# Group results written at every token by TensorE, with the local results accumulated on top, for pairs 0 to 3

## What was changed

For pairs 0 to 3 `spread_group_results` multiplies the group probabilities, each column read four times by a broadcast, so that the group result stands at each of the 576 tokens in the banks of the local results; `results` then accumulates the local products on top (`start=False`), and ScalarE copies the sum to `xT` (`copy_results`) where VectorE added it before (`add_scales`). `gprT` is laid out by head, so that the columns of one head lie together. The orders of loads, of GpSimd, ScalarE, VectorE and TensorE in the front are rewritten, four of its `keep_busy` matmuls go, and the scores of pair 4 move behind the results of pair 3. Pairs 4 to 15 keep the old path, with their waits counted anew.

```diff
--- before.py
+++ after.py
@@ -210,7 +210,7 @@
         pr = [place(f"pr{n}", [P, 2, SLOTS, KEYS]) for n in range(2)]
         gpr = [place(f"gpr{n}", [P, G // GQ, G]) for n in range(2)]
         prT = place("prT", [P, 6, P])
-        gprT = place("gprT", [P, 2, G // GQ, 2 * GQ])
+        gprT = place("gprT", [P, 2, 2, G])
         goT = place("goT", [P, G])
 
 
@@ -438,10 +438,10 @@
             load_in1(1)
             load_in1(2)
             load_vblk(2)
+            load_v4(3)
+            load_vblk(3)
+            load_in1(3)
             load_qk(4)
-            load_v4(3)
-            load_in1(3)
-            load_vblk(3)
             sp.dma_start(gs[:], g_ln).then_inc(g_loaded, DMA)
             load_v4(4)
             load_out1(0)
@@ -643,28 +643,28 @@
             nc.gpsimd.memset(minus_half[:], -0.5).then_inc(consts_set, 1)
 
             sum_q(0)
+            pool.wait_ge(q_summed, 2)
+            sum_v(0)
             sum_q(1)
             pool.wait_ge(q_summed, 4)
-            sum_v(0)
             group_probs(0)
             sum_q(2)
             sum_k(2)
+            sum_v(1)
             group_probs(1)
-            sum_v(1)
             sum_q(3)
-            pool.wait_ge(q_summed, 8)
+            sum_k(3)
             group_probs(2)
-            sum_k(3)
             sum_v(2)
             split_quarter(0, 0)
-            sum_q(4)
-            sum_k(4)
             group_probs(3)
             sum_v(3)
             split_quarter(0, 1)
+            sum_q(4)
+            sum_k(4)
             split_quarter(0, 2)
+            split_quarter(0, 3)
             sum_v(4)
-            split_quarter(0, 3)
 
             for t in range(TILES):
                 i = pair_of(t)
@@ -746,14 +746,23 @@
                 elif x == 2:
                     dst, src = prT[0:KEYS, 4:6, :], bank[0:KEYS, 0:2 * P].rearrange("p (m q) -> p m q", q=P)
                 else:
-                    dst = gprT[0:GC, x // 2, :, :]
-                    src = bank[0:GC, 0:2 * G].rearrange("p (c q) -> p c q", q=2 * GQ)
+                    dst = gprT[0:GC, x // 2, :, :].rearrange("p h (m r) -> p m h r", r=GQ)
+                    src = bank[0:GC, 0:2 * G].rearrange("p (m h r) -> p m h r", h=2, r=GQ)
                 nc.scalar.activation(dst, src, ACT.Copy).then_inc(prT_copied, 1)
 
             def copy_group_out(i):
                 act.wait_ge(gout_ready, i + 1)
                 need(act, out_added, 3 * i)
                 nc.scalar.activation(goT[:], o_ps_pair(i, 2, 0, G), ACT.Copy).then_inc(gout_copied, 1)
+
+            def copy_results(i):
+                act.wait_ge(out_ready, i + 1)
+                dst = pair_columns(i, 0, 4 * PIECE).rearrange("p (k b t) -> p k b t", b=2, t=PIECE)
+                for b in range(2):
+                    nc.scalar.activation(dst[:, :, b], o_ps_pair(i, b, 0, 2 * PIECE).rearrange("p (k t) -> p k t", k=2),
+                                         ACT.Copy).then_inc(out_added, 1)
+                nc.scalar.activation(pair_columns(i, 4 * PIECE, LAST), o_ps_pair(i, 0, 2 * PIECE, LAST),
+                                     ACT.Copy).then_inc(out_added, 1)
 
             def split_in1(c):
                 act.wait_ge(in1_loaded[c // 2], DMA)
@@ -857,36 +866,39 @@
             copy_probsT(0, 1)
             copy_probsT(0, 3)
             group_exp(1)
-            copy_group_out(0)
             split_in1(0)
             split_in1(1)
+            copy_results(0)
             copy_probsT(1, 0)
             copy_probsT(1, 2)
-            group_exp(2)
             copy_probsT(1, 1)
             copy_probsT(1, 3)
+            group_exp(2)
             local_exp(2)
-            copy_group_out(1)
             split_quarter(0, 0)
             split_in1(2)
-            for x in t_order(2):
-                copy_probsT(2, x)
+            copy_results(1)
+            copy_probsT(2, 1)
+            copy_probsT(2, 3)
             group_exp(3)
-            copy_group_out(2)
+            copy_probsT(2, 0)
+            copy_probsT(2, 2)
+            local_exp(3)
             split_quarter(0, 1)
             split_in1(3)
-            local_exp(3)
-            for c in range(4, 7):
-                split_in1(c)
+            copy_results(2)
             copy_probsT(3, 1)
             copy_probsT(3, 3)
             split_quarter(0, 2)
+            split_in1(4)
             copy_probsT(3, 0)
             copy_probsT(3, 2)
-            copy_group_out(3)
+            split_in1(5)
+            split_in1(6)
+            split_in1(7)
+            copy_results(3)
+            split_quarter(0, 3)
             local_exp(4)
-            split_in1(7)
-            split_quarter(0, 3)
             group_exp(4)
 
             for t in range(TILES):
@@ -1166,7 +1178,7 @@
 
             def add_scales(i):
                 dve.wait_ge(out_ready, i + 1)
-                dve.wait_ge(gout_copied, i + 1)
+                dve.wait_ge(gout_copied, i - FRONT + 1)
                 gn = BLK // 2
                 dst = pair_columns(i, 0, 4 * PIECE).rearrange("p (k b g r) -> p k b g r", b=2, g=gn, r=FACTOR)
                 coarse = goT[:, 0:4 * gn].rearrange("p (k b g) -> p k b g", b=2, g=gn)
@@ -1241,25 +1253,19 @@
             group_max(1)
             local_probs(1)
             group_sums(1)
-            add_scales(0)
+            split_in1(0)
             group_max(2)
-            split_in1(0)
+            split_in1(1)
             local_shift(2)
-            split_in1(1)
             probs(2)
-            add_scales(1)
             group_max(3)
+            local_shift(3)
             split_in1(2)
-            local_shift(3)
-            add_scales(2)
             probs(3)
+            for c in range(3, FC1):
+                split_in1(c)
             local_shift(4)
-            split_in1(3)
-            split_in1(4)
-            add_scales(3)
             group_max(4)
-            for c in range(5, FC1):
-                split_in1(c)
 
             for t in range(TILES):
                 i = pair_of(t)
@@ -1401,7 +1407,7 @@
                 n, was = i % 2, before_in_banks(i)
 
                 if i > FRONT:
-                    pe.wait_ge(gout_copied, i)
+                    pe.wait_ge(gout_copied, i - FRONT)
                 else:
                     need(pe, out_added, 3 * (was + 1))
                 for h in range(2 if i < BANDED else 0):
@@ -1425,7 +1431,7 @@
                 if i > FRONT:
                     pe.wait_ge(out_added, 3 * i)
                 else:
-                    need(pe, gout_copied, was + 1)
+                    need(pe, prT_copied, 4 * (was + 1))
                 for c in range(G // GQ):
                     last = nc.tensor.matmul(g_ps(i)[:, c, :], qgT[n][:, c, :], kgT[n][:], start=True, stop=True)
                 last.then_inc(gscores_ready, 1)
@@ -1457,17 +1463,42 @@
                                                    ident[0:2 * GQ, 0:2 * GQ])
                 last.then_inc(prT_ready, 1)
 
+            def spread_group_results(i, b):
+
+                n = i % 2
+                if b == 0:
+                    pe.wait_ge(v_summed, i + 1)
+                    pe.wait_ge(prT_copied, 4 * i + (2 if i > 1 else 4))
+                else:
+                    pe.wait_ge(prT_copied, 4 * i + 4)
+                gn = PIECE // FACTOR
+                for c in range(2):
+                    for h in range(2):
+                        half = slice(h * D, (h + 1) * D)
+                        probs = gprT[0:GC, c, h, :]
+                        some = probs[:, 0:4 * gn].rearrange("p (k b g) -> p k b g", b=2, g=gn)[:, :, b]
+                        last = nc.tensor.matmul(o_ps_pair(i, b, 0, 2 * PIECE)[half, :], vsums[n][0:GC, 2 * h + c, :],
+                                                some.unsqueeze(3).broadcast_to([GC, 2, gn, FACTOR]),
+                                                start=(c == 0), stop=False, skip_group_check=True)
+                        if b == 0:
+                            some = probs[:, 4 * gn:G].unsqueeze(2).broadcast_to([GC, LAST // FACTOR, FACTOR])
+                            nc.tensor.matmul(o_ps_pair(i, b, 2 * PIECE, LAST)[half, :], vsums[n][0:GC, 2 * h + c, :],
+                                             some, start=False, stop=False, skip_group_check=True)
+                if b == 1:
+                    last.then_inc(gout_ready, 1)
+
             def results(i):
                 n = i % 2
-                pe.wait_ge(v_summed, i + 1)
-                pe.wait_ge(prT_copied, 4 * i + (2 if i > 1 else 4))
-                for h in range(2):
+                if i >= FRONT:
+                    pe.wait_ge(v_summed, i + 1)
+                    pe.wait_ge(prT_copied, 4 * i + 2)
+                for h in range(2 if i >= FRONT else 0):
                     for c in range(2):
                         last = nc.tensor.matmul(o_ps_pair(i, 2, 0, G)[h * D:(h + 1) * D, :],
-                                                vsums[n][0:GC, 2 * h + c, :],
```

(32 more changed lines are left out.)

## What the kernel has to compute

```python
def sm_attn(qq, kk, vv):
    s = scale * np.matmul(qq, kk.transpose(0, 1, 3, 2))
    s = s - np.max(s, axis=-1, keepdims=True)
    a = np.exp(s)
    a = a / (np.sum(a, axis=-1, keepdims=True) + 1e-09)
    return np.matmul(a, vv)
out_d = sm_attn(q_d, k_d, v_d)               # q_d, k_d, v_d: means over 4 tokens
out_up = np.repeat(out_d, factor, axis=2)    # factor = 4
scores = scale * np.matmul(q, k.transpose(0, 1, 3, 2))
scores = np.where(np.abs(pos[:, None] - pos[None, :]) < factor, scores, -1e9)
...
out_local = np.matmul(attn, v)
return out_up + out_local
# then, on x of 2304 x 512:
h = x @ w_in                                 # 512 -> 1024
solu = h * softmax(h)
x2 = layer_norm(solu, g_ln) @ w_out          # 1024 -> 512
h = x2 @ w_in2                               # 512 -> 2048
out = (h * np.cos(h)) @ w_out2               # 2048 -> 512
```

## Baseline

| | |
|---|---|
| median of 3 runs | 683.69 us (682.97 to 684.0) |
| span of the profiled execution | 683.4 us |
| TensorE busy | 673.7 us (99%) |
| VectorE busy | 438.3 us (64%) |
| ScalarE busy | 405.2 us (59%) |
| GpSimd busy | 204.9 us (30%) |
| chain that ended last | 96% TensorE, 3% VectorE, 1% ScalarE |

### Its profile

The page is one execution under the profiler, slowest core; times in us unless marked ns, Lnnn a source line. Parts: engine busy times, 40 slices in busy tenths (PEclk is TensorE's granted clock), DMA queues, the critical chain, the costliest instruction groups (busy, mean ns, idle before and its releaser), DMA issues.

```text
span 683.4 us, 12796 instructions
## 1 busy us (share of the span) xinstructions
PE 673.7 (99%) x4767; PEld 598.9 (88%) x4767; DVE 438.3 (64%) x836; ACT 405.2 (59%) x857; POOL 204.9 (30%) x301
## 2 busy tenths in 40 slices
PE   7899999999999999999999999999999999999998
PEld 4678889889889899999899988999889998899986
DVE  6788887665662233358787879966665676555563
ACT  4668976555564756466566666654544766444544
POOL 5898854554523555402122231400000000000000
PEclk9999999999999999999999999999999999999999
DMA  8973422222000000536434445443222336322202
GB/s 278 276 226 129 140 91 78 77 76 77 26 1 1 1 1 1 185 139 226 176 138 166 179 155 211 129 179 109 108 108 107 119 128 242 142 110 107 108 2 92
DMA packets 20286, 82.78 MB, mean 121 GB/s; under 512 B 1920, under 2 KB 8064, under 8 KB 17152
## 3 DMA queue, kind: packets, MB, share of 16 engines
q1 hardware_dynamic: 20224, 81.96, 34.6%
HBM read 62.56 MB, written 19.40 MB: 120 GB/s over the span
## 4 chain that ended last, share of the span: by engine, by line
PE 96%; DVE 3%; issue 1%; ACT 1%; POOL 0%; ACTq 0%; POOLq 0%; DVEq 0%
PE ps L1683 29%; PE ps L1660 26%; PE ps L1546 15%; PE ps L1508 15%; PE ps L1528 2%; PE ps L1480 2%; PE ps L1430 1%; PE ps L1415 1%; PE ps L1466 1%; PE ps L1440 1%; PE ps L1455 1%; PE ps L1555 1%; DVE soft L1124 0%; PE ps L1444 0%; DVE xT L1175 0%
## 5 line engine op out<-in xcount | busy, mean ns | idle before, releaser
L1660 PE MATMUL ps<-y_parts,w_parts 128*128 128x384 f32 x1008 | 184.7, 336 | 0.0
L1660 PEld LDWEIGHTS ps<-y_parts,w_parts 128*128 128x128 f32 x1008 | 177.2, 188 | 3.8 <-ACT part L973 0.2
L1683 PE MATMUL ps<-wo,g_hi 128*128 128x512 f32 x576 | 178.2, 390 | 0.0
L1683 PEld LDWEIGHTS ps<-wo,g_hi 128*128 128x128 f32 x576 | 107.5, 188 | 20.6
L1683 PE MATMUL ps<-wo,g_lo 128*128 128x512 f32 x288 | 113.0, 392 | 0.0
L1318 DVE TENSOR_TENSOR h<-ps,part 128x384 f32<-128x384 f32 x72 | 40.0, 555 | 99.7 <-PE ps L1660 99.5
L1546 PE MATMUL ps<-ln_hi,w_split 128*128 128x384 f32 x384 | 103.3, 339 | 0.0
L973 ACT ACTIVATE part<-ps 128x384 f32<-128x384 f32 x72 | 35.2, 489 | 70.8 <-PE ps L1660 70.8
L1508 PE MATMUL ps<-w_split,x_hi 128*128 128x512 f32 x288 | 72.8, 395 | 0.7 <-DVE xT L1179 0.5
L1546 PEld LDWEIGHTS ps<-ln_hi,w_split 128*128 128x128 f32 x384 | 69.8, 188 | 0.0
L1546 PE MATMUL ps<-ln_lo,w_split 128*128 128x384 f32 x192 | 64.3, 335 | 0.0
(11 more groups left out here) (116 smaller groups left out, 956.8 us busy)
## 6 DMA issues: line engine op xcount, KB each, us to landing
w_parts<-w_kept SPq DMA_DIRECT2D x16, 1792.0 KB, 7.3
w_kept<-w_parts SPq DMA_DIRECT2D x8, 1792.0 KB, 6.7
qk_in<-in_qk SPq DMA_DIRECT2D x16, 586.0 KB, 3.9
vblk<-in_v_blocks SPq DMA_DIRECT2D x16, 384.0 KB, 5.7
v<-in_v_rows SPq DMA_DIRECT2D x16, 288.0 KB
result<-o_sb SPq DMA_DIRECT2D x18, 256.0 KB, 6.0
xT<-in_w_in SPq DMA_DIRECT2D x8, 512.0 KB, 7.8
raw_wo<-in_w_out SPq DMA_DIRECT2D x8, 512.0 KB, 8.6
```

Of the source, the lines that this page charges most:

```text
L1660: last = nc.tensor.matmul(product_ps(s, k), w[:, m, a, c, :], y_parts[:, n, b, c, :], start=(not adds and c == 0 and m == 0 and n == 0), s ...
L1683: last = nc.tensor.matmul(o_ps(tile), g[n][:, t * P:(t + 1) * P], wo[:, p, w, f, :], start=(first and m == 0), stop=(done and m == 2))
```

## Expected

Cross-engine chains bound the front before, TensorE after: 21.2 + 6.2 - 1.0 - 1.5 = 24.9 us plus about 0.3 of waits, against 23.86, so the front ends 1.3 us later: 685.0 us, between 682.0 and 688.0.

## Timing with the edit

The edit hardly moved the run time (+0.36%).

The changed kernel takes 686.41 us (median of 7 runs, 684.99 to 687.29) against 683.69 us before (7 runs, 682.93 to 685.34). The ratio is 1.0036 with a 95% interval of 1.0026 to 1.0046, so it is slower by 0.36%, about 2.5 us; the medians differ by 2.7. The span of the profiled execution is 684.7 us, and that execution took 686.62 us.

The account below looks back on a forecast made before the run.

Parts of the forecast that it names:

- The size of the helper: Group results of pairs 0 to 3 on TensorE: 2304 columns a pair for 576, 2.2 us, 1.55 more a pair, 6.2 for four.
- the forecast's strongest rival: Helper's column halves overlap fully: it costs 1.7 us, time 682.3 us; faster by over 0.2% had chance 0.27.
- VectorE's relief: Front, pairs 0 to 3: 0.69 + 0.26 us of VectorE addition a pair removed, about as long a copy put on ScalarE.
- 1.5 us given back by the clock: Group scores, band and scores around 25 to 30 us stay at full clock, about 1.85 us instead of 1.72 + 0.53 + 1.10.
- the forecast's front of before: First group results at 15.34 us to first hidden product at 39.20: 23.86 us, TensorE busy 21.22.
- TensorE's need in the changed front: TensorE work before the first hidden product: 21.2 + 6.2 - 1.0 - 1.5 = 24.9 us, and about 0.3 of waits.
- the softmax of pair 4: Behind the front: its scores run while ScalarE copies, and it is just hidden by the 5.7 us first hidden product.

## Afterwards

### Why the prediction was right, and where its sum was not

The direction was right and the time within the range: forecast 685.0 us (682.0 to 688.0), 1.3 us slower; measured 686.4 us, 2.5 us slower by the ratio and 2.7 by the medians. That it came so near owes something to luck: two errors in the sum had opposite signs, and the waits behind the front were not in it.

**The main cause** is the TensorE work that the spread adds to a front that it fills. The group results of a pair take 2.15 us where they took 0.65. From the first group results to the first hidden product the kernel before needs 22.5 us in an execution at full clock and has TensorE busy for 19.8 of them; the changed kernel needs 24.0 us in each of three traces, and in two of these TensorE is busy all the time. With the spread left out of the changed kernel and nothing else moved, this stretch is 22.5 us again and the kernel took 683.4 us, 3.0 us less. So 1.5 us of the price are made in the front. The rest, about 1.2 us, is made behind it, by waits of TensorE that are told below.

**The size of the helper was right.** Forecast 2.2 us a pair, by columns and with the two column halves overlapping; measured 2.15. The second call for a pair, 8 passes of 232 columns that alternate the two column halves of the array, takes 0.78 us in the chain of waits, 98 ns a pass; at the rate of the group scores, which use 96 columns of the array at a time (6 passes of 144 in 0.73 us), a pass would take 196 ns. So there the halves overlap fully. The first call, where each half has two products in a row, takes the other 1.37 us, 0.50 ns a column instead of 0.42. Even at 0.42 throughout, its 2304 columns in two passes each would take 1.95 us (an estimate), so the 1.7 us of the forecast's strongest rival were out of reach. The Trainium skill, "TensorE: Matmul & The Clock Gate", Part 3 on packing small matmuls, says that products that fill few columns of the array run at the same time when they lie in different column groups; the trace agrees, with this 98 ns.

**The forecast that VectorE's relief would not pay was right.** VectorE lost 0.95 us a pair, and nothing came of it. With the method in the old orders and VectorE copying the sums in place of ScalarE, the time was 687.3 us against 687.6, from different sessions, and the front 25.7 us against 26.8: giving VectorE that work back was no loss, and taking it off ScalarE was worth up to 1.1 us of front there.

**The term that was wrong: 1.5 us given back by the clock.** The forecast read a granted clock of 0.73 between 25 and 30 us in the one trace of the kernel before and took it for a part of that kernel. It was a part of that execution. A second trace of the same kernel had TensorE busy 3.55 of the 5 us ahead of that stretch, as the first had (3.54), and the clock stayed at 1.00; the first hidden product then started at 37.6 us and not at 39.2. The first trace has a mean clock of 0.997 over its span; of 79 other executions of the kernel before 12 had 0.998 or less, and they took 685.4 us in the median where the others took 683.6. So there was nothing to give back in the usual execution, and the forecast's front of before, 23.9 us, was 1.4 us too long. The Trainium skill, "TensorE: Matmul & The Clock Gate", Part 1, says of a kernel's start that the number of its products that run at the low clock varies from run to run; these two traces show the same for a spell in the middle of the front, with 1.4 us between them.

**A second error, of the other sign, hid it.** The forecast summed TensorE's need in the changed front to 24.9 us and 0.3 of waits, 25.2 in all; it was 24.0 us, with TensorE busy for 23.6 to 24.0 of them. The terms measured one by one don't give 24.0 either: 19.8 us at full clock, 6.0 more for the spread and 1.0 less for the fillers are 24.8. Where the other 0.8 us went is not shown. So a front forecast to grow by 1.3 us, from 23.9 to 25.2, grew by 1.5, from 22.5 to 24.0. This agreement is luck.

**Behind the front.** The forecast looked at the softmax of pair 4 and found it just hidden; it was, no wait stands at its transposes. One pair later TensorE waits 0.7 to 0.8 us for group probabilities from GpSimd, and in one of the two traces 0.6 us more inside a group of scores. From the first to the fourth hidden product the changed kernel needs 33.7 and 34.4 us, where an undisturbed stretch is 32.7; from there to the end all kernels need the same 611.6 us. A part of the wait at pair 5 is a late load: GpSimd waits 0.5 us there for q and k, and with a 1 MB load moved behind those of pairs 5 and 6 TensorE's wait fell to 0.2 us. A part comes from the new orders: with the scores of pair 4 and the load of its q and k put back where they were the wait was gone, but the front grew by 1.2 us, and the kernel took 686.7 us.

The kernel before can have this wait too (0.7 us in its second trace), but its usual execution seems not to: its median span at full clock, 681.8 us, is what a front of 22.5 us and 32.7 us behind it give, with a start at 15.0 us (an estimate: 15.0 + 22.5 + 32.7 + 611.6 = 681.8). Nor does an early front bring it on by itself: with the group results left out the first hidden product started at 37.2 us and no wait followed. With the 1 MB load moved in both kernels, the changed one was still 2.5 us slower (685.7 against 683.2 us). With eight fillers gone as well it took 684.8 us, its trace had no wait behind the front, and the 1.6 us left are about the 1.4 by which its front is longer.

**What the rewritten orders did.** The method put into the old orders took 687.6 us, with a front of 26.8 us: ScalarE took the exponential of pair 3 only after the copy of pair 2's sum, which waits for the longer results. The new orders put that exponential first and took 1.2 to 1.3 us less in all, with 2.8 us off the front and 1.1 to 1.8 us of waits added behind it. Used without the method, in my placement of copies and additions, they took 688.3 us: TensorE ran dry (busy 2.97 of 5 us) and the clock fell to 0.77. So neither half of the change is good alone, and both together don't reach the kernel before.

**What stays open.** Why 4.2 us of repeated group products made the front only 1.7 us longer, while 6 us of spread in the same orders made it 4.4 us longer, is shown only in part (the late exponential of pair 3, and the copy on ScalarE with up to 1.1 us). The wait of 0.6 us inside a group of scores, in the changed kernel's second trace and in the one with the 1 MB load moved, has no releaser in the profile and wasn't pursued. Nor is it shown why the wait at pair 5 comes in some executions of the kernel before and not in others. The split into front and rest goes by two or three traces of each kernel.

### What to carry to other kernels

Before a chain is moved from one engine to another, ask which engine each stretch has free: 3.8 us less on VectorE bought nothing, 6 us more on TensorE cost 2.5. An order written by hand fits one set of durations; after a change of method both the old and the new order have to be timed with it, as each half alone was slower than both. Take two traces of the baseline before a cold clock, or any one-off stretch, is counted as a gain, and compare the mean clocks and spans of all its executions with the traced one. Measure a stage from its own start to its own end: here its start alone moved by 0.9 us between two executions of one kernel. When waits appear behind a stage that was changed, look at which load the next stage waits for.

### What the runs showed of the hardware

- The granted clock after the same idleness is not the same each time. The kernel before had TensorE busy 3.54 and 3.55 of 5 us ahead of the same stretch in two executions, with the same three waits (0.31, 0.66 and 0.49 us in one, 0.31, 0.65 and 0.49 in the other); the clock behind it was 0.73 in one and 1.00 in the other, and the group scores, band and scores there took 3.35 us or 1.96 us.
- A wait can cost more than its length. With GpSimd's scaling put ahead of its deviation TensorE stood idle for 1.3 us in three, then ran about 3 us at the low clock, and its score group took 1.28 us instead of 0.74.
- Reading a moving operand with each column repeated four times by a broadcast showed no extra cost: 98 ns for a pass of 232 columns, two halves overlapping, is 0.42 ns a column, half of the 0.85 ns that the group scores take with distinct columns and no overlap. The same overlapping products with distinct columns were not run.
